# Rebuilding the expert routing of a two-layer mixture-of-experts kernel

## The diff under test

Routing is written anew, for both layers.

- **Logits**: bias first in `lg_part`, and ScalarE copies the logits ahead of the rows (`lg_evac`). All sums but the one with the last head pair are done before that pair arrives.
- **One-hot** of the expert directly in bf16.
- **Place** as one number: 128 x (blocks before the expert) + rank. The block count is (tokens + 127) shifted right by 7, its running sum a scan; the block of a token is its place shifted right by 7, the slot is the rest.
- **Token table**: `in_blk` and `in_slot` in bf16, and the token number in two exact parts (`place`), so 24 bf16 products of 21 columns. `in_slot` is twelve operations of 128 elements, released in four groups of three. It has a buffer of its own (it shared `A` before).
- **Gates** leave the table: the gate is split into three bf16 parts whose sum is exact, and twelve products of their own (`gate_ps`) come after the token table; three VectorE operations sum them (`gates_out`).
- **Order**: tokens are handed over first; control words and gates come after them. GpSimd issues the first gather ahead of its loads of control words, and the first two gathers of a layer take their indices from `tok` itself.
- **Fillers**: 10 and 14 in place of 18 and 16.

The diff, cut to its core:

```diff
-        in_slot = A[:].rearrange("p a b c t -> p (a b c) t")
-        assert 4 * CF == NT
-        in_blk = sb("in_blk", [P, NT, 3, NTAB])
+        in_slot = sb("in_slot", [P, NT, P], BF16)
+        in_blk = sb("in_blk", [P, NT, NTAB], BF16)
+        of_token = sb("of_token", [P, NT, 2, NTAB], BF16)
+        of_gate = sb("of_gate", [P, NT, 3, NTAB], BF16)
...
+                def fetch(column, n):
+                    hold()
+                    pool.indirect_dma_start(xrow[:, 0:wide], None, src[:, :],
+                                            bass.IndirectOffsetOnAxis(ap=column, axis=0),
+                                            bounds_check=bound, oob_is_err=False).then_inc(x_in[m], 16)
+                if m == 0:
+                    pool.wait_ge(x_stored, 16 * (NG // 2))
+                pool.wait_ge(tok_ready[m], 1)
+                fetch(tok[:, 0:1], 0)
...
-                gather(tok[:, 1:2], 1)
+                fetch(tok[:, 1:2], 1)
...
-                nc.scalar.activation(out_pair[i % 2][:, chunks, g % 2, :], rows[:, :, 0:HD], ACT.Copy)
-                nc.scalar.activation(lg_part[:, b, chunks, :, q], rows[:, :, HD:DG], ACT.Copy).then_inc(rows_evac, 1)
+                nc.scalar.activation(lg_part[:, b, chunks, :, q + 1], rows[:, :, HD:DG], ACT.Copy).then_inc(lg_evac, 1)
+                nc.scalar.activation(out_pair[i % 2][:, chunks, g % 2, :], rows[:, :, 0:HD], ACT.Copy).then_inc(rows_evac, 1)
...
-                for _ in range(18):
+                for _ in range(10):
                     keep_warm(h_ps[0][:])
                 for t in range(NT):
-                    if t % (NT // 2) == 0:
-                        pe.wait_ge(places_ready[m], 1 + t // (NT // 2))
-                    ins = nc.tensor.matmul(tab_ps[:, 0:3 * NTAB], in_slot[:, t, :],
-                                           in_blk[:, t].rearrange("p a b -> p (a b)"),
+                    if t % CF == 0:
+                        pe.wait_ge(places_ready[m], 1 + t // CF)
+                    for z in range(2):
+                        ins = nc.tensor.matmul(tab_ps[:, 0:NTAB], in_slot[:, t, :], of_token[:, t, z, :],
+                                               start=(t == 0 and z == 0), stop=(t == NT - 1 and z == 1))
+                ins.then_inc(tab_filled[m], 1)
+                for _ in range(14):
+                    keep_warm(h_ps[0][:])
+                pe.wait_ge(gate_split[m], 1)
+                for t in range(NT):
+                    ins = nc.tensor.matmul(gate_ps, in_slot[:, t, :], of_gate[:, t].rearrange("p a b -> p (a b)"),
                                            start=(t == 0), stop=(t == NT - 1))
-                ins.then_inc(tab_filled[m], 1)
-                for _ in range(16):
-                    keep_warm(h_ps[0][:])
+                ins.then_inc(gate_filled[m], 1)
...
+            dve.wait_ge(lg_evac, 2 * (NG - 1))
+            step(nc.vector.tensor_reduce(lg[:, 0:CH, :].rearrange("p c e -> p (c e)"),
+                                         lg_part[:, 0].rearrange("p c e n -> p (c e) n"), AX.X, ALU.add))
+            step(nc.vector.tensor_reduce(lg_sum[:].rearrange("p c e -> p (c e)"),
+                                         lg_part[:, 1, :, :, 0:GB].rearrange("p c e n -> p (c e) n"), AX.X, ALU.add))
+            pos_f = red[:, 6, :]
...
-                    dve.wait_ge(rows_evac, 2 * NG)
-                    for b in range(B):
-                        step(nc.vector.tensor_reduce(lg[:, b * CH:(b + 1) * CH, :].rearrange("p c e -> p (c e)"),
-                                                     lg_part[:, b].rearrange("p c e n -> p (c e) n"), AX.X, ALU.add))
+                    dve.wait_ge(lg_evac, 2 * NG)
+                    step(nc.vector.tensor_tensor(lg[:, CH:NT, :], lg_sum[:], lg_part[:, 1, :, :, GB], ALU.add))
...
-                step(nc.vector.tensor_tensor(ohf[:], over_t(e_less[:]), over_e(em), ALU.is_equal))
-                nc.vector.tensor_copy(oh[:, 0:NT, :], ohf[:]).then_inc(oh_ready[m], 1)
+                nc.vector.tensor_tensor(oh[:, 0:NT, :], over_t(e_less[:]), over_e(em), ALU.is_equal
+                                        ).then_inc(oh_ready[m], 1)
...
+                step(nc.vector.tensor_scalar_add(filled[:], rk_ps[:, NT * E:(NT + 1) * E], float(P - 1)))
+                step(nc.vector.tensor_single_scalar(nblk[:], filled[:], LOG_P, ALU.arith_shift_right))
+                step(nc.vector.tensor_tensor_scan(cum[:, 1:E + 1], run_on[:], nblk[:], 0.0, ALU.mult, ALU.add))
+                step(nc.vector.scalar_tensor_tensor(ranked[:], over_t(cum[:, 0:E]), float(P),
+                                                    rk_ps[:, 0:NT * E].rearrange("p (t e) -> p t e", e=E),
+                                                    ALU.mult, ALU.add))
+                step(nc.vector.tensor_tensor(ranked[:], ranked[:], oh[:, 0:NT, :], ALU.mult))
+                step(nc.vector.tensor_reduce(pos_f, ranked[:], AX.X, ALU.add))
+                step(nc.vector.tensor_copy(pos[:], pos_f))
+                step(nc.vector.tensor_single_scalar(blk[:], pos[:], LOG_P, ALU.arith_shift_right))
+                if m == 1:
+                    dve.wait_ge(tab_filled[0], 1)
+                    dve.wait_ge(gate_filled[0], 1)
+                narrow = [P, NT, NTAB]
+                n = link(nc.vector.tensor_tensor(in_blk[:], blk_no[:].unsqueeze(1).to_broadcast(narrow),
+                                                 blk[:].unsqueeze(2).to_broadcast(narrow), ALU.is_equal))
+                s = link(nc.vector.scalar_tensor_tensor(within, blk[:], -float(P), pos_f, ALU.mult, ALU.add))
+                linked(n)
+                nc.vector.tensor_tensor(of_token[:], in_blk[:].unsqueeze(2).to_broadcast([P, NT, 2, NTAB]),
+                                        place[:].unsqueeze(3).to_broadcast([P, NT, 2, NTAB]), ALU.mult)
+                linked(s)
+                for t in range(NT):
+                    ins = nc.vector.tensor_single_scalar(in_slot[:, t, :], slot_no[:], within[:, t:t + 1], ALU.is_equal)
+                    if t % CF == CF - 1:
+                        ins.then_inc(places_ready[m], 1)
+                dve.wait_ge(tab_filled[m], 1)
+                nc.vector.tensor_scalar_add(tok[:], tab_ps[:, 0:NTAB], float(NOBODY)).then_inc(tok_ready[m], 1)
+                step(nc.vector.tensor_tensor(bcmp[:], blk_no[:].unsqueeze(2).to_broadcast([P, NTAB, E]),
+                                             cum[:, 1:E + 1].unsqueeze(1).to_broadcast([P, NTAB, E]), ALU.is_ge))
+                step(nc.vector.tensor_reduce(tokf[:], bcmp[:], AX.X, ALU.add))
+                step(nc.vector.tensor_copy(expert[:], tokf[:]))
+                nc.vector.tensor_scalar_add(ctl[m][:, WAIT, :], tokf[:], float(first_expert(m) + 1))
+                nc.vector.tensor_scalar_add(ctl[m][:, CUM, 0:E + 1], cum[:], 1.0)
+                nc.vector.tensor_copy(ctl[m][:, CUM, E + 1:E + 2], cum[:, E:E + 1])
+                nc.vector.tensor_scalar_add(ctl[m][:, CUM, E + 2:E + 3], cum[:, E:E + 1], -1.0)
+                nc.vector.tensor_single_scalar(ctl[m][:, SLOT, :], expert[:], NSLOT - 1, ALU.bitwise_and
+                                               ).then_inc(ctl_ready[m], 1)
...
-                n = link(nc.vector.tensor_copy(tot[:], rk_ps[:, NT * E:(NT + 1) * E]))
-                r = link(nc.vector.tensor_tensor(lg[:], rk_ps[:, 0:NT * E].rearrange("p (t e) -> p t e", e=E), ohf[:],
-                                                 ALU.mult))
-                linked(n)
-                n = link(nc.vector.tensor_tensor(cmp[:], tot[:].unsqueeze(2).to_broadcast([P, E, NT]),
-                                                 mult128[:].unsqueeze(1).to_broadcast([P, E, NT]), ALU.is_gt))
...
-                slots_of(slice(0, NT // 2))
-                linked(n)
-                nc.vector.tensor_tensor(in_blk[:, :, 1, :], in_blk[:, :, 0, :],
-                                        token[:].unsqueeze(2).to_broadcast(narrow), ALU.mult)
-                nc.vector.tensor_tensor(in_blk[:, :, 2, :], in_blk[:, :, 0, :],
-                                        gate.unsqueeze(2).to_broadcast(narrow), ALU.mult).then_inc(places_ready[m], 1)
-                slots_of(slice(NT // 2, NT)).then_inc(places_ready[m], 1)
-                for q in range(E // NSLOT, 0, -1):
-                    step(nc.vector.tensor_single_scalar(ctlf[:, CUM, :], ctlf[:, SLOT, :], float(NSLOT), ALU.is_ge))
-                    step(nc.vector.scalar_tensor_tensor(ctlf[:, SLOT, :], ctlf[:, CUM, :], -float(NSLOT),
-                                                        ctlf[:, SLOT, :], ALU.mult, ALU.add))
-                nc.vector.tensor_scalar_add(ctlf[:, CUM, 0:E + 1], cum[:], 1.0)
-                nc.vector.tensor_copy(ctlf[:, CUM, E + 1:E + 2], cum[:, E:E + 1])
-                step(nc.vector.tensor_scalar_add(ctlf[:, CUM, E + 2:E + 3], cum[:, E:E + 1], -1.0))
-                nc.vector.tensor_copy(ctl[m][:], ctlf[:]).then_inc(ctl_ready[m], 1)
...
```

(19 more changed lines are left out.)

105 lines of the change are left out of this document (32 added, 73 removed).

## What the kernel has to compute

```python
x = attention(r, k, v, w, u).reshape(N, D)
# first layer (the second is the same without the bias,
# and drops tokens whose place in their expert is >= capacity)
logits = x @ w_gate + modality_bias[modality_id]
e_idx = argmax(logits, axis=1)
probs = exp(logits - logits.max(-1)); probs /= probs.sum(-1) + 1e-9
gate_w = probs[arange(N), e_idx]
for e in range(E):
    mask = e_idx == e
    out[mask] = gate_w[mask, None] * (relu(x[mask] @ w1[e]) @ w2[e])
```

## Where the time went without the edit

| | |
|---|---|
| median of 3 runs | 467.96 us (464.56 to 472.22) |
| the profiled execution | 469.77 us, span 468.0 us |
| busy: TensorE, VectorE, ScalarE, GpSimd | 427.2, 362.8, 330.6, 120.9 us |
| gathers: count, median from issue to landing | 34, 3.2 us |

### Profiler output for the unedited kernel

One profiled execution on the slowest core, in us unless ns is written; L12 is line 12 of the kernel. 1 busy time (PEld: TensorE's weight loads), 2 busy tenths in 40 slices (PEclk: granted clock), 3 DMA queues, 4 the chain that ended last, 5 costly groups with the idle time before them and its releaser, 6 DMA issues.

```text
span 468.0 us, 9143 instructions
## 1 busy us (share of the span) xinstructions
PE 427.2 (91%) x2820; PEld 361.5 (77%) x2820; DVE 362.8 (78%) x508; ACT 330.6 (71%) x556; POOL 120.9 (26%) x151
## 2 busy tenths in 40 slices
PE   7999899793999999999999929699999999999991
PEld 3889787652888888888888815588888888888881
DVE  7989798574788788888788516688888888888870
ACT  1577567513788888888888410689899999899860
POOL 4000000003142222222222200235444445444440
PEclk9599989987999999999999978799999999999997
DMA  8378868296711018675010026576786866001000
GB/s 278 106 254 281 339 208 275 101 372 221 279 35 34 22 30 287 197 264 169 34 41 23 17 46 242 179 279 220 253 272 215 291 228 224 22 25 40 21 17 5
DMA packets 39042, 75.42 MB, mean 161 GB/s; under 512 B 7236, under 2 KB 26782, under 8 KB 39024
## 3 DMA queue, kind: packets, MB, share of 16 engines
q1 hardware_dynamic: 33376, 65.59, 41.2%
q0 software_dynamic: 4096, 9.55, 5.9%
q10 hardware_dynamic: 1552, 0.05, 0.2%
HBM read 70.04 MB, written 8.31 MB: 167 GB/s over the span
## 4 chain that ended last, share of the span: by engine, by line
PE 76%; DMA 9%; DVE 8%; issue 2%; SPq 1%; DVEq 1%; ACT 1%; POOL 0%; POOLq 0%; ACTq 0%
PE bank L836 19%; PE bank L802 18%; PE bank L841 9%; PE bank L813 9%; PE bank L820 6%; DMA rkt<-in_rk_dram 4%; DMA xrow<-x_rows,gidx 3%; PE bank L775 3%; PE bank L703 2%; PE bank L789 2%; PE bank L710 2%; PE bank L665 2%; PE bank L688 1%; PE bank L720 1%; PE bank L782 1%
## 5 line engine op out<-in xcount | busy, mean ns | idle before, releaser
L1137 DVE TENSOR_TENSOR w_parts<-w1s,w_parts 128x1536 fp32r<-128x1536 f32 x60 | 105.4, 1759 | 45.4 <-ACT w_parts L569 45.4
L1145 DVE TENSOR_TENSOR w_parts<-w2s,w_parts 128x768 fp32r<-128x768 f32 x120 | 107.9, 957 | 0.0
L569 ACT ACTIVATE w_parts<-w1s 128x1536 fp32r x60 | 88.7, 1482 | 20.5 <-SPq L328 11.5
L802 PE MATMUL bank<-w_parts,xT_hi 128*128 128x512 f32 x360 | 98.7, 405 | 1.2 <-ACT xT_hi L583 1.2
L836 PE MATMUL bank<-w_parts,hT_hi 128*128 128x384 f32 x480 | 96.2, 341 | 0.5
L576 ACT ACTIVATE w_parts<-w2s 128x768 fp32r x120 | 94.6, 838 | 2.5
L836 PEld LDWEIGHTS bank<-w_parts,hT_hi 128*128 128x128 f32 x480 | 82.5, 188 | 7.2 <-issue 7.2
L802 PEld LDWEIGHTS bank<-w_parts,xT_hi 128*128 128x128 f32 x360 | 67.9, 193 | 14.3 <-DVE w_parts L1137 1.1
L408 POOL COPY gidx<-tok 128x1 int32 (+1 forms) x34 | 19.1, 561 | 177.7 <-DVE tok L1127 115.9
L813 PE MATMUL bank<-w_parts,xT_lo 128*128 128x512 f32 x180 | 52.9, 403 | 0.0
L841 PE MATMUL bank<-w_parts,hT_lo 128*128 128x384 f32 x240 | 51.2, 334 | 0.0
(11 more groups left out here) (137 smaller groups left out, 491.8 us busy)
## 6 DMA issues: line engine op xcount, KB each, us to landing
w1s<-in_moe_w_dram SPq DMA_DIRECT2D x14, 1536.0 KB, 6.6
w2s<-in_moe_w_dram SPq DMA_DIRECT2D x14, 1536.0 KB, 7.2
rkt<-in_rk_dram SPq DMA_DIRECT2D x8, 768.0 KB, 6.9
wt<-in_w_dram SPq DMA_DIRECT2D x8, 416.0 KB, 5.8
vt<-in_v_dram SPq DMA_DIRECT2D x8, 384.0 KB, 3.7
w1s<-in_moe_w_dram SPq DMA_DIRECT2D x4, 768.0 KB, 5.5
w2s<-in_moe_w_dram SPq DMA_DIRECT2D x4, 768.0 KB, 6.0
x_rows<-out_pair SPq DMA_DIRECT2D x4, 576.0 KB, 4.3
```

The source lines that it names most:

```text
L569: nc.scalar.activation(w1c[:, HI, :, cols], w1s[:, bass.ds(s, 1), :, cols].rearrange("p a k n -> p (a k) n"), ACT.Copy).then_inc(w1_hi[m], 1)
L802: nc.tensor.matmul(h_ps[f][:], xT[HI][:, q, :], w1c[:, z, q, cols], start=(q == 0 and z == HI), stop=False)
L1137: nc.vector.tensor_tensor(w1c[:, LO, :, cols], w1s[:, bass.ds(s, 1), :, cols].rearrange("p a k n -> p (a k) n"), w1c[:, HI, :, cols].bitca ...
L1145: nc.vector.tensor_tensor(w2c[:, LO, ks, :].rearrange("p k n -> p (k n)"), w2s[:, bass.ds(s, 1), ks, :].rearrange("p a k n -> p (a k n)"), ...
```

## A guess before measuring

TensorE holds 76% of the chain, so only its waits ahead of the two expert passes count. Gains of 5.6 + 1.6 = 7.2 us take 469.77 to 462.6; the runs' median is 1.81 lower: 460.7, range 456.0 to 466.0.

## On the chip

Faster: a run takes 1.5% less time than it did.

The changed kernel takes 459.78 us (median of 4 runs, 456.93 to 462.19), the kernel before beside it 467.56 (4 runs, 464.56 to 472.22): a ratio of 0.985, with a 95% interval of 0.980 to 0.990. That is a real gain that stays within 2%. The profiled execution took 460.93 (before 469.77), its span 459.2 (468.0).

What follows compares the result with a forecast made beforehand.

Steps and rivals of the forecast that it cites:

- First pass: Routing ahead of the first expert pass: first expert product at 109.0 in place of 114.67, a gain of 5.6 us.
- The maximum: First pass, VectorE's maximum over the logits: starts near 91.4 in place of 92.40, 1.0 us saved.
- the twelve slot one-hots: VectorE, between ranks and token table: 0.15 us each, 1.8 in all, within 0.7 to 2.8.
- the flight: First pass, first gather from issue to landing beside the queued expert loads: 6.9 us, landing at 107.5 in place of 113.15.
- the step from landing to first product: First pass, from the gather's landing to TensorE's first expert product: stays at 1.5 us, so the product starts at 109.0.
- The cover: First pass, VectorE's work behind the tokens: hidden by the gather, first half of the low weights ready at 107.5, 1.5 to spare.
- Second pass: Routing ahead of the second expert pass: gather 5.1 us earlier, but the expert's load limits the gain to 1.6, between 1.0 and 2.0.
- The signs that the prediction set for this pass: After rank products: ScalarE's first conversion about 12.2, first product 16.0 if right; first low weights later than 14 if wrong.
- TensorE starts warm: Rival, first expert products of both passes: clock stays at 2.4 GHz, 1.0 to 2.9 us more gain, 457.8 to 459.7; chance 0.30.
- The gather waits for all the queued loads: Rival, first pass: gather lands near 113 whenever issued, total gain only 2.1 us, 465.9; chance 0.15.
- The row that the prediction took against this rival: Gather issued at 188.72 beside a load issued at 188.87 took 6.7 us, taken as showing it does not wait for loads.
- VectorE's small steps cost more: Rival, some forty short VectorE operations per pass: at 6 us more in all, 3.7 slower, 471.7; chance 0.06.

Runs made afterwards that it cites:

- warm: Changed kernel with more TensorE filler products: 12 and 6 behind the two passes' gate products, 10 behind the second pass's transposes; 454.4 us in a single run.
- warm_timed: The kernel of warm again, timed beside the kernel before: 456.26 us (6 runs), a ratio of 0.982 to the kernel before.
- tok_last: Changed kernel, token numbers made behind control words and gates, GpSimd's register loads ahead of its first gather; attention's end to first expert product 19.75 us, 2.8 more.
- hold_g1: Changed kernel, GpSimd clearing an unused buffer ahead of the first pass's first gather; attention's end to first expert product grew by 1.85 us.
- hold_g2: Changed kernel, GpSimd clearing an unused buffer ahead of the second pass's first gather; landing of second logits to first product 19.28 us, from 19.16.
- x_first: Changed kernel, in the second pass ScalarE copies the transposed rows right behind its first weight conversion; landing of second logits to first product 18.08 us, from 19.16.
- one_hots_f32: Changed kernel with slot one-hots, block one-hots and both tables' operands in float32 in place of bf16; attention's end to first expert product 25.48 us.

## Afterwards

### Why the prediction was right, and where it was not

The forecast of 460.7 stands beside 459.78, and its 7.2 us beside 6.7 in the two places it spoke of (A-P, and L to P). But the parts are 6.8 and -0.1, not 5.6 and 1.6. Two errors nearly cancel, so that the total came out so close is in part luck.

**First pass, right in every step.** The maximum starts 0.9 earlier against the end of attention (1.0 forecast). From the rank products to the block one-hot VectorE takes 1.90 (1.9), the twelve slot one-hots 1.96 (1.8). The tokens stand 8.5 behind the end of attention (8.8), the gather at 9.45 (9.7). Three terms were a little too dear: tokens and gather by 0.3, the flight of 6.36 by 0.5 (6.9 forecast), and the step from landing to first product, 1.17 in place of 1.5, by 0.3, since TensorE was at its higher clock there (granted 1.00 from 100 to 104 in the windows below; it had risen while the fillers ran) and the transposes took 0.56 in place of 0.90. That is the 1.2 that the pass gave beyond the forecast. Of the 6.8, 5.8 are the gather's earlier issue; the shorter flight (0.6) and the faster transposes (0.35) are not the routing's arithmetic, and the flight lay between 6.1 and 7.0 in all runs but one whatever the routing. The cover held as well: the first low weights, 102.83 for 3.43 in two halves, were ready 0.8 before the product, and the low part of x was there when it was asked for.

By the Trainium skill ("VectorE: DVE Perf Modes", section on the TRN2 errata) the twelve one-hots were to take, by estimate, 2.3 us at one element a cycle and 1.1 at four. They took 1.96 to 2.04 in bf16 and 2.43 in float32, so they lie between the two, nearer the first; all twelve have one length, so the runs do not tell a rate from a fixed part.

**Second pass, the step that failed.** The prediction put it so: "the first half is ready no sooner than 295.2, against a first product at 297.29: at most 2.0", and took 1.6. The low half was indeed no bound: in the changed kernel it is ready at 286.3, and the product starts at 287.78. I had followed the load to VectorE and not through ScalarE's own queue, where the copy of the transposed rows stands behind four weight conversions:

```profile
282.94 2.86 ACT L576 ACTIVATE w_parts<-w1s 128x1536 fp32r x2 [12.46 <-SPq L332]
285.71 1.56 ACT L583 ACTIVATE w_parts<-w2s 128x768 fp32r x2
287.17 0.47 ACT L590 ACTIVATE xT_hi<-bank 128x384 fp32r<-128x384 f32 x1
```

The last line has no idle time before it. In the kernel before the same copy had some (ScalarE's timeline there):

```profile
296.66 0.49 ACT L583 ACTIVATE xT_hi<-bank 128x384 fp32r<-128x384 f32 x1 [0.50 <-PE bank L775]
```

From ScalarE's first conversion to the first product there are 4.83 or 4.84 in six of the runs and in the changed kernel, whatever the routing did (the column S-P). In the kernel before it was 5.45, so the most that any routing could win there was 0.6, not 1.6. The load then came 0.7 later (L-S 14.32 against 13.63). In the ten profiles where that load waits for the logits and ScalarE for the load, the interval is 13.5 to 14.8, and one kernel had 13.83 and 14.81 (warm, warm_timed). So this is scatter of the load, not a cost of the gather beside it: in tok_last, where the gather is issued only when the load is nearly through, it is 14.31 as well. The row that would have told me was there to be read: ScalarE's idle time of only 0.50 ahead of that copy, at 296.66. The signs that the prediction set for this pass showed the miss: counted from the rank products (270.12), ScalarE's first conversion came after 12.8 (12.2 forecast), the first low weights after 14.5 (more than 14 was to mean wrong), the first product after 17.7 (16.0).

**The rivals.** *TensorE starts warm* had 0.30, and did not happen. In the first pass the clock was still up when the first products began, and fell during them; in the second it was down already (2.92 for six; a running block takes 1.55 for six, of which the 1.39 of the earlier trace rows is the part on the chain). Windows of the changed kernel (the granted clock is the third number from the end):

```profile
98.00:100.00 2.00, 2.00 (x8) 0.79 (x7) 1.73 (x12) 0.37 (x1) 1.04 (x1) 0.76 1.05 389
100.00:102.00 2.00, 1.43 (x17) 0.62 (x14) 0.85 (x1) 2.00 (x2) 0.00 (x0) 1.00 1.06 403
102.00:104.00 2.00, 0.00 (x0) 0.00 (x0) 1.17 (x1) 1.95 (x3) 0.00 (x0) 1.00 1.04 403
104.00:106.00 2.00, 1.17 (x5) 0.88 (x6) 2.00 (x2) 1.16 (x3) 0.34 (x1) 0.94 1.02 385
106.00:108.00 2.00, 2.00 (x6) 1.53 (x5) 1.93 (x6) 0.79 (x2) 1.14 (x1) 0.50 1.05 373
108.00:110.00 2.00, 2.00 (x7) 1.58 (x7) 2.00 (x4) 0.69 (x2) 0.00 (x0) 0.70 0.87 310
```

From first product to the transposes of h the first block takes 5.82 against 5.54 before, in the second pass 6.88 against 6.34: 0.8 lost in these two profiles, by the second block 0.4 (the columns P-2). In hold_g1, hold_g2, tok_last and x_first the two stretches take 5.6 to 6.6 and 6.4 to 7.1, so that a loss of this size is not clear of scatter; that a higher clock there is worth time is what warm shows. The engine had stood idle for 2.8 us ahead of the first pass's rows. In the second pass it stood from 279.3 to 281.7 and from 282.2 to 283.7, and the transposes behind that took 0.90 again.

*The gather waits for all the queued loads* is refuted by the same windows: it landed at 104.21, while the transfers held a share above 0.8 until 110; and in hold_g1 it landed 1.8 later behind the end of attention when it was issued 2.0 later. The row that the prediction took against this rival was weak: the gather of 188.72 landed at 195.4, and the load issued at 188.87 at 195.7, so it could hardly tell the two apart. By the Trainium skill ("DMA: Bandwidth & Descriptors", section on queues, rings and completion order) the engines alternate between queues, and the traces agree: the first gather of the first pass took 6.1 to 7.0 beside loads (5.1 in one_hots_f32, where it came 8 us later), that of the second about 6 beside the ninth expert's load and 3.0 to 3.3 with little or none beside it. *VectorE's small steps cost more* is refuted as well; they cost 0.16 to 0.27, within what the earlier trace rows show.

### What to carry to other kernels

When a chain gets shorter, follow every other input of the next instruction through the whole queue of the engine that makes it, not only to the transfer that feeds it; an engine that converts weights first and copies the gathered rows after is a bound of its own. Time that is saved ahead of a matrix engine can become an idle stretch, for which the first block then pays in clock: the 1.0 us that bf16 saved came back as 0.9 of slower products. Where a stage that nobody touched scatters by 10 us, compare stages between landmarks, and go on to the second iteration, where the next transfer may take the gain back.

### What the runs showed of the hardware

GpSimd clearing a buffer stopped VectorE. In hold_g1 a conversion of 21 numbers, which otherwise takes 0.18 us, ran until GpSimd's clear had ended at 102.85, and in hold_g2 the same one took 2.12. VectorE's timeline of hold_g1:

```profile
100.34 0.33 DVE L1091 TENSOR_REDUCE tokf<-bcmp 128x21 f32<-128x168 f32 x1
100.70 2.17 DVE L1092 CAST expert<-tokf 128x21 int32<-128x21 f32 x1
102.91 0.18 DVE L1093 TENSOR_SCALAR ctl<-tokf 128x21 int32<-128x21 f32 x1
```

The reduction ahead of it ran beside the same clear without delay. The Trainium skill ("SBUF — State Buffer", section on two separate sides) says that the two engines share a pair of ports under an exclusive lock, which a VectorE operation needs only in some cases; the trace agrees so far, one operation being held to the end of the clear and the one ahead of it not at all. In which mode the conversion ran the trace does not say.

The float32 table products cost 0.207 a pass at the lower granted clock (9.92 / 48) and 0.117 at the higher (2.81 / 24), so 24 of them cost 5.0 or 2.8 us according to the clock that TensorE had there.
